# Shorter key loads with a fourth buffer, routing by 8, 8, 4 and 4 tiles, and W_out's halves side by side

### What does this kernel compute?

```python
def _attn_ref(q, k, v, mem_k, mem_v):              # B=4, H=8, S=768, D=64, 8 memory keys
    ...
    for c in range(nc):                            # chunks of 32 queries
        l_start, r_end = max(0, c_start - 16), min(S, c_end + 8)
        k_full = np.concatenate([mem_k, k[:, :, l_start:r_end]], axis=2)
        v_full = np.concatenate([mem_v, v[:, :, l_start:r_end]], axis=2)
        a = softmax(scale * q_c @ k_full.T)
        out[:, :, c_start:c_end] = a @ v_full

def _moe_ref(x, ...):                              # x 3072 x 512, 8 experts, F=1024
    logits = x @ w_gate + modality_bias[modality_id]
    e_idx = argmax(logits); gate_w = softmax(logits)[e_idx]
    out[mask] = gate_w * (relu(x[mask] @ w1[e]) @ w2[e])    # for each expert e

def _moe2_ref(x, w_in, w_out):                     # 512 -> 2048 -> 512
    h = x @ w_in
    return elu(h) @ w_out
```

### What does the change do?

Each tile's key rows hold the 32 keys of a chunk, then the 8 memory keys, and so on, so that neighbouring chunks share their halo: a row has 184 keys in place of 4 times 64. There are four input buffers for three. The routes are of 8, 8, 4 and 4 tiles; the first expert is chosen after two of them (16 tiles), and x stays in 12 buffers. The first item's product takes the high parts first; the last route stands ahead of the low parts of the weights on VectorE; the first expert's W2 is loaded by SyncE's queue. W_out's high and low pieces lie next to each other, and the first two are split as soon as the last item's first layer is done. Some small copies move from VectorE to ScalarE, ScalarE's stores of the items come later in its order, and the last group's second to last piece no longer waits for the last one.

```diff
-NBUF = 3
+NBUF = 4
-ROUTE_STEPS = 14
-LOGIT_LAG = TPB + 1
-RANK_LAG = TPB + 2
-FIRST_AT = 2 * TPB + RANK_LAG + 1
-X_BUFS = 2 * TPB
+ROUTES = ((0, 8), (8, 8), (16, 4), (20, 4))
+N_ROUTES = len(ROUTES)
+R_MAX = max(n for _, n in ROUTES)
+FIRST_ROUTE = 1
+X_BUFS = 12
+ROUTE_STEPS = (14, 16, 15, 14)
+ROUTE_BASE = tuple(sum(ROUTE_STEPS[:b]) for b in range(N_ROUTES))
+ROUTE_OF = {at + t: (b, t) for b, (at, n) in enumerate(ROUTES) for t in range(n)}
+LOGITS_AT, RANKS_AT = ({at + n - 1 + lag: b for b, (at, n) in enumerate(ROUTES)} for lag in (2, 3))
+FIRST_AT = sum(ROUTES[FIRST_ROUTE]) + 3
-K_COLS = PAIRS * CPT * KEYS
+K_STEP = CHUNK + MEM
+K_ROW = K_STEP * CPT + HALO
+K_COLS = PAIRS * K_ROW
 V_COLS = CPT * PAIRS * (HD + 1)
 K_PITCH = K_COLS + Q_COLS
+QK_COLS = 2 * K_COLS + Q_COLS
...
@@ -288,8 +299,9 @@
 
 
         def k_of(g, r, c):
-            at = KEYS * (CPT * r + c)
-            return qk_in[g % NBUF].rearrange("p (h c) -> p h c", h=2)[:, :, at:at + KEYS]
+
+            at = K_ROW * r + K_STEP * c
+            return keys_in[g % NBUF][:, :, at:at + KEYS]
...
         def w_out_at(low, f):
-            at = 2 * PART + PART * low + D * f
+            at = 2 * PART + PIECE * (2 * (f // PER) + low) + D * (f % PER)
             return W[:, at:at + D]
...
-            for n in range(X_BUFS):
-                sp.wait_ge(scattered[n], 16 * (2 if n < TPB else 1))
+            for g in range(sum(ROUTES[FIRST_ROUTE])):
+                sp.wait_ge(scattered[g % X_BUFS], 16 * (g // X_BUFS + 1))
             first = sp.value_load(first_row[0:1, 0:1], min_val=0, max_val=XS_ROWS - REGION)
             for i in range(FIRST_ITEMS):
                 sp.dma_start(rows[i], xs[bass.ds(first + P * i, P), :]).then_inc(rows_loaded[i], 16)
+            for n in range(PIECES):
+                sp.dma_start(*w2_piece(w2, first_raw(PIECES + n), e, n)).then_inc(first_staged[PIECES + n], 16)
-            for n in range(TPB, X_BUFS):
+            for n in range(X_BUFS):
                 sp.wait_ge(scattered[n], 32)
...
+            for side in key_sides(3):
+                nc.gpsimd.memset(side, 0.0).then_inc(keys_zero[3], 1)
+            for h in range(2):
+                nc.gpsimd.memset(v_win[3][:, h, :], 0.0).then_inc(values_zero[3], 1)
+            index(preference, [[0, R_MAX], [-1, E]], base=E)
+            index(region_start, [[REGION, E], [0, R_MAX]])
-                for t in range(TPB):
-                    g = TPB * b + t
+                at, n = ROUTES[b]
+                for g in range(at, at + n):
...
-            for b in range(BATCH - 1):
+            for b in range(N_ROUTES):
                 scatter(b)
-
-
-            pool.wait_ge(first_known, 2)
-            e = pool.value_load(first_expert[0:1, 0:1], min_val=0, max_val=E - 1)
-            for n in range(PIECES):
-                pool.dma_start(*w2_piece(w2, first_raw(PIECES + n), e, n)).then_inc(first_staged[PIECES + n], 16)
-            scatter(BATCH - 1)
...
-            wait_alone(pool, layer2_done, items + 1, pool_seen)
+            wait_alone(pool, h_done, items * 2 + 1, pool_seen)
             for m in range(LAST_PIECES):
-                at = 2 * PART + PIECE * m
-                high, low = W[:, at:at + PIECE], W[:, at + PART:at + PART + PIECE]
+                if m == LAST_PIECES // 2:
+                    wait_alone(pool, layer2_done, items + 1, pool_seen)
+                at = 2 * PART + 2 * PIECE * m
+                high, low = W[:, at:at + PIECE], W[:, at + PIECE:at + 2 * PIECE]
...
-                if s >= RANK_LAG and (s - RANK_LAG) % TPB == 0:
-                    ranks_in((s - RANK_LAG) // TPB)
+                if s in RANKS_AT:
+                    ranks_in(RANKS_AT[s])
                 outputs(s)
                 if s == FIRST_AT:
-                    count(BATCH - 2)
+                    count(FIRST_ROUTE)
             turn_x(N_TILES - 1)
             gate(N_TILES - 2)
-            gate(N_TILES - 1)
...
-                if isinstance(i, int) and i == 0:
-                    pe.wait_ge(xT_ready, N_TILES)
-                else:
+                first = isinstance(i, int) and i == 0
+                if not first:
                     pe.wait_ge(xl_ready, i)
                 pe.wait_ge(rows_loaded[j], 16 * (use + 1))
                 for kk in range(KD):
-                    done = nc.tensor.transpose(psX[:, P * kk:P * kk + P], rows[j][:, P * kk:P * kk + P], ident)
+                    done = nc.tensor.transpose((psX0 if first else psX)[:, P * kk:P * kk + P], rows[j][:, P * kk:P * kk + P], ident)
...
-            def layer1(j, at, n, by_piece=False):
+            def layer1_first(part, low, last=False):
+
+                for n in range(2):
+                    for kk in range(KD // PIECES * part, KD // PIECES * (part + 1)):
+                        at = F * kk + BANK * n
+                        if low:
+                            end = last and kk == KD - 1
+                            done = nc.tensor.matmul(psH[:, n, :], xh[0][:, kk, :], W[:, RANK + at + HALF:RANK + at + HALF + BANK], start=False, stop=end)
+                        else:
+                            nc.tensor.matmul(psH[:, n, :], xh[0][:, kk, :], W[:, RANK + at:RANK + at + BANK], start=(kk == 0), stop=False)
+                            nc.tensor.matmul(psH[:, n, :], xl[0][:, kk, :], W[:, RANK + at:RANK + at + BANK], start=False, stop=False)
+                    if last:
+                        done.then_inc(h_done, 1)
+
+            def layer1(j, at, n):
 
                 for kk in range(KD):
-                    if by_piece and kk % (KD // PIECES) == 0:
-                        pe.wait_ge(split_done, kk // (KD // PIECES) + 1)
                     w_high = w_cols(at + F * kk + BANK * n, BANK)
...
             turn_rows(0, 0, 0)
+            gate(N_TILES - 1)
             pe.wait_ge(xh_ready, 1)
             pe.wait_ge(xl_ready, 1)
-            layer1(0, RANK, 0, by_piece=True)
-            ranks_in(BATCH - 1)
-            layer1(0, RANK, 1)
+            pe.wait_ge(split_high, 1)
+            layer1_first(0, 0)
+            ranks_in(N_ROUTES - 1)
+            pe.wait_ge(split_high, 2)
+            layer1_first(1, 0)
+            pe.wait_ge(split_done, 1)
+            layer1_first(0, 1)
+            count(N_ROUTES - 1)
+            pe.wait_ge(split_done, 2)
+            layer1_first(1, 1, last=True)
             turn_rows(1, 1, 0)
-            count(BATCH - 1)
             pe.wait_ge(xh_ready, 2)
             pe.wait_ge(xl_ready, 2)
             pe.wait_ge(h_ready, 1)
             group(n, n % 2, final=True)
+            down(n, KF2 - 2)
             pe.wait_ge(gh_ready, KF2 * (n + 1))
             pe.wait_ge(gl_ready, KF2 * (n + 1))
             for t in range(GROUP):
-                down_rows(n, KF2 - 2, t)
                 down_rows(n, KF2 - 1, t).then_inc(row_done, 1)
...
@@ scalar engine
+                of = psX0 if isinstance(i, int) and i == 0 else psX
+                nc.scalar.activation(xh[j].rearrange("p k s -> p (k s)"), of[:, :], ACT.Copy).then_inc(xh_ready, 1)
+                nc.scalar.activation(tags[:, bass.ds(2 * i, 2)], rows[j][:, D:ROW], ACT.Copy).then_inc(tags_ready, 1)
 
...
+                nc.scalar.activation(y[:, D:D + 1], tags[:, bass.ds(2 * i + 1, 1)], ACT.Copy).then_inc(id_ready, 1)
+                act.wait_ge(id_ready, i + 2)
                 dst = act.value_load(item_dst[0:1, bass.ds(i, 1)], min_val=0, max_val=N_TOK)
                 act.dma_start(ys[bass.ds(dst, P), :], y).then_inc(y_stored, 16)
 
             act.sem_inc(y_stored, 16)
...
                 if s >= 1:
                     copy_xT(s - 1)
-                if s >= LOGIT_LAG + 1 and (s - LOGIT_LAG - 1) % TPB == 0:
-                    weigh((s - LOGIT_LAG - 1) // TPB)
+                if s - 1 in LOGITS_AT:
+                    weigh(LOGITS_AT[s - 1])
                 if s + 1 < N_TILES:
                     exponents(s + 1)
             copy_xT(N_TILES - 1)
 
 
+            high_x(0, 0)
             high_w(0)
-            high_x(0, 0)
+            weigh(N_ROUTES - 1)
             high_w(1)
-            weigh(BATCH - 1)
             relu(0, 0, 0)
             high_w(2)
             relu(0, 0, 1)
@@ -887,11 +921,11 @@
 
 
             def item(i, j):
+                store(i - 2)
                 relu(i, j, 0)
                 high_h(i - 1)
                 relu(i, j, 1)
                 high_x(i + 1, 1 - j)
-                store(i - 1)
 
             act.wait_ge(dst_known, 1)
             items = items_of(act)
@@ -899,7 +933,6 @@
             relu(2, 0, 0)
             relu(2, 0, 1)
             high_x(3, 1)
-            store(1)
             with act.Fori(1, N_ITEMS // 2 + 1) as m:
                 with act.If(2 * m + 1 < items):
                     item(2 * m + 1, 1)
@@ -912,9 +945,11 @@
                 nc.scalar.activation(gxh[j][:, :, P * t:P * t + P], psGX[t % 2][:, :].rearrange("p (k s) -> p k s", k=KD), ACT.Copy).then_inc(gxh_ready, 1)
 
```

(133 more changed lines are left out.)

17 lines of the change are left out of this document (5 added, 12 removed).

### Where does the old version spend its time?

The page is one execution under the profiler, slowest core; times in us unless marked ns, Lnnn a source line. Parts: engine busy times, 40 slices in busy tenths (PEclk is TensorE's granted clock), DMA queues, the critical chain, the costliest instruction groups (busy, mean ns, idle before and its releaser), DMA issues.

```text
span 1056.3 us, 16496 instructions
## 1 busy us (share of the span) xinstructions
PE 988.2 (94%) x5904; PEld 809.6 (77%) x5905; DVE 466.1 (44%) x844; ACT 259.3 (25%) x405; POOL 175.5 (17%) x122
## 2 busy tenths in 40 slices
PE   5988677999999999996899999999999999999995
PEld 4877555788888888885688888888888888888884
DVE  5765564422222322224754545454454545445442
ACT  2433331222222222222122223222222222222220
POOL 3022225600064640003700100010010001001001
PEclk9999878999999999999999999999999999999998
DMA  7999837411143341111201101010110101001001
GB/s 258 334 339 322 295 102 218 163 49 40 40 129 120 98 141 40 42 68 52 88 1 40 40 1 41 1 40 1 41 40 0 40 0 40 0 0 40 1 1 40
DMA packets 29773, 88.26 MB, mean 84 GB/s; under 512 B 4512, under 2 KB 4512, under 8 KB 29728
## 3 DMA queue, kind: packets, MB, share of 16 engines
q1 hardware_dynamic: 16432, 49.27, 14.0%
q0 software_dynamic: 8736, 31.49, 8.7%
q10 hardware_dynamic: 4560, 6.88, 1.7%
HBM read 66.08 MB, written 21.54 MB: 83 GB/s over the span
## 4 chain that ended last, share of the span: by engine, by line
PE 83%; DMA 6%; DVE 5%; SPq 2%; issue 2%; ACT 2%; POOL 1%; ACTq 0%; DVEq 0%; POOLq 0%
PE duo L759 8%; PE duo L760 8%; PE duo L761 8%; PE duo L639 4%; PE duo L640 4%; PE duo L641 4%; PE solo L655 4%; PE solo L657 4%; PE solo L656 4%; PE solo L767 4%; PE duo L769 4%; PE duo L767 4%; PE duo L768 4%; PE solo L769 4%; PE solo L768 4%; DMA W_plain<-in_qk 3%
## 5 line engine op out<-in xcount | busy, mean ns | idle before, releaser
L759 PE MATMUL duo<-mem_r,W 128*128 128x512 f32 x384 | 154.4, 402 | 6.3 <-DVE mem L1258 6.3
L760 PE MATMUL duo<-mem_r,W 128*128 128x512 f32 x384 | 152.3, 397 | 0.0
L761 PE MATMUL duo<-mem_r,W 128*128 128x512 f32 x384 | 151.6, 395 | 0.0
L928 ACT ACTIVATE mem<-mem 128x512 f32<-128x512 f32 x96 | 60.7, 632 | 292.6 <-DVE mem L1253 292.6
L1253 DVE TENSOR_SCALAR mem<-duo 128x512 f32<-128x512 f32 x96 | 66.4, 691 | 132.2 <-PE duo L761 131.5
L510 POOL DMA_INDIRECT out<-staging,mem x24 | 23.4, 974 | 503.6 <-DVE staging L1244 499.0
L1260 DVE TENSOR_TENSOR mem_r<-mem,mem_r 128x512 fp32r<-128x512 f32 x96 | 69.0, 719 | 66.9 <-ACT mem_r L930 66.9
L639 PE MATMUL duo<-W,mem_r 128*128 (+1 forms) x208 | 86.9, 418 | 5.9 <-DVE mem_r L1092 3.5
L930 ACT ACTIVATE mem_r<-mem 128x512 fp32r<-128x512 f32 x96 | 60.6, 632 | 127.9 <-DVE mem L1258 127.9
L759 PEld LDWEIGHTS duo<-mem_r,W 128*128 128x128 f32 x384 | 72.7, 189 | 24.1 <-issue 7.9
L842 ACT ACTIVATE mem<-duo 128x512 f32<-128x512 f32 x52 | 31.1, 598 | 234.2 <-PE duo L641 234.2
(11 more groups left out here) (185 smaller groups left out, 1559.9 us busy)
## 6 DMA issues: line engine op xcount, KB each, us to landing
W_plain<-in_qk SPq DMA_DIRECT2D x48, 384.0 KB, 5.5
W_plain<-in_v SPq DMA_DIRECT2D x48, 260.0 KB, 4.9
staging<-in_moe_w POOLq DMA_DIRECT2D x8, 1024.0 KB, 6.9
mem<-xs SPq DMA_DIRECT2D x27, 257.0 KB, 2.7
ys<-mem ACTq DMA_DIRECT2D x26, 256.5 KB, 3.7
mem<-ys SPq DMA_DIRECT2D x6, 1026.0 KB, 5.4
staging<-in_moe_w_in POOLq DMA_DIRECT2D x4, 1024.0 KB, 6.5
staging<-in_moe_w_out POOLq DMA_DIRECT2D x4, 1024.0 KB, 6.3
```

What stands on the lines that cost most here:

```text
L759: nc.tensor.matmul(psA[f % 2], w_in_at(0, kk, f), gxh[j][:, kk, :], start=(kk == 0), stop=False)
L760: nc.tensor.matmul(psA[f % 2], w_in_at(0, kk, f), gxl[j][:, kk, :], start=False, stop=False)
L761: done = nc.tensor.matmul(psA[f % 2], w_in_at(1, kk, f), gxh[j][:, kk, :], start=False, stop=(kk == KD - 1))
```

### What were the times without the change?

| What | Number |
|---|---|
| Median time | 1060.23 us |
| Profiled execution, its span | 1058.07 us, 1056.3 us |
| TensorE busy (PE) | 988.2 us, 94% |
| VectorE, ScalarE, GpSimd busy | 466.1, 259.3, 175.5 us |
| Key and query loads (in_qk) | 48 of 384.0 KB |
| Value loads (in_v) | 48 of 260.0 KB |
| TensorE on the attention's last tile until | 124.3 us |
| Two attention steps (L579) begin at | 99.26 and 102.99 us |
| First item: rows turned, first product (L623, L639) | 134.04, 136.59 us |
| Third item: first product (L639) | 176.97 us |
| VectorE's addition of -1 (L1256), mean of 96 | 0.540 us |

### Faster or slower?

Faster: a run takes 2.9% less time than it did.

The changed kernel takes 1030.20 us (median of four runs, 1029.66 to 1032.42) against 1060.88 us beside it: 30.7 us less, a ratio of 0.9714 with a 95% interval of 0.9694 to 0.9734. The profiled execution took 1030.18 us, its span is 1028.4 us against 1056.3.

What follows compares the result with a forecast made beforehand. TensorE, busy for 94% of the span, was taken to lose its time at the seams. Gains of 4 + 8 + 2 + 2 + 3 = 19 us gave 1041 us, range 1030 to 1053.

Steps and rivals of the forecast that it cites:

- the seams: Where TensorE, busy for 94% of the span, loses time; the change was expected to act at three: attention, first items, last stage.
- Attention: TensorE waits 9.6 us for keys and queries; shorter key rows and a fourth buffer, less scatter waits, gain about 4 us net.
- two waits for the reuse of the twelve buffers: Attention: tiles 12 and 20 wait for a scatter placed about 7.5 us earlier, while one takes 8.92 us to land.
- eight stalls of 3 us each: Strongest way to a slower kernel: scatters land late behind queued loads, eight tiles stall VectorE, 1065 us; chance of slower 0.06.
- The first item: TensorE waits 9.8 us for sorted rows; choosing the expert from 16 tiles, two steps earlier, brings 8 us, high parts first about 2.
- Taking the high parts first: First items: beginning with the high parts, before any subtraction, brings about 2 us.
- The third item: The padding stands on its chain; the last route ahead of the weights' low parts brings perhaps 2 us.
- The padding: At 161.03 us, on the chain to the third item; the last route's new place keeps it from taking back the gain.
- The last stage: GpSimd's splitting of W_out slows VectorE from 494.5 to 522.7 us, TensorE idles 8.4 us; splitting half earlier returns about 3 us.
- the item loop: Expected to stay as it is, since TensorE hardly waits there; no gain counted.

### Why was the prediction right, and where its terms were off?

The forecast was 1041 us, with 1030 to 1053 as the range; the kernel takes 1030.2, 30.7 us less than before and not 19. The direction and the seams were right; the sizes were not. The sum was 11 us short, and the time lies only 0.2 us inside the range.

**The main cause is the loads of keys: shorter rows together with the fourth buffer.** With these alone the kernel before went from 1059.1 to 1047.8 us, 11.3 of the 30.7 us. TensorE's waits for keys fell from 9.6 to 2.6 us and the attention's last outputs came 9.6 us earlier. Taken out of the changed kernel (three buffers, long keys), they cost 16.0 us: 1046.2 for 1030.2. No other single part that was tested is worth more than 5 us.

**Attention, forecast 4 us, measured 11.1: this is the term that was mis-sized.** Two more executions of the same attention code ended it 9.0 and 5.3 us earlier than before, so the size is itself uncertain. The forecast began with the 9.6 us of waits for keys and left 4 of them. Part of what it took off are two waits for the reuse of the twelve buffers in which a tile's rows x stand until GpSimd has scattered them (8.92 less 7.5 us each); for the rest it gives no working. What the runs showed in its place:
- The reuse cost little. The 8.92 us is the landing of the last scatter of a group, and tiles 12 and 20 wait for the first one. Of the second route's eight in the changed kernel the first took 6.2 us and the last 9.51. The time left is shorter too, 5.2 us for tile 12 and 6.1 for tile 20 in place of 7.5; VectorE's waits for scatters sum to 0.2 us. It is a near thing: in another execution of the same attention code the first scatter took 7.0 us, VectorE waited 2.1 us at tile 12, TensorE's granted clock dropped to its lower level, 32 output products took 1.96 us for 1.09, and the attention ended 5.8 us later, 5.1 of them lost within two tiles. But eight stalls of 3 us each, and with them 1065 us, came in no run.
- It counted only the waits. After the waits of 2.06 and 3.75 us for keys before the change the granted clock was 0.71 from 65 to 70 us and 0.66 from 95 to 100, part of the time at the lower of its two levels (1.2 for 2.4 GHz). From 50 to 100 us it was 0.93 before and 1.00 after, and TensorE's busy time rose from 41.6 to 48.0 us.
- It left out the start: the first tile's products begin 1.2 us earlier (10.92 for 12.14 us). Part of this may be chance, as the same code began at 12.04 us in another execution.

**What the fourth buffer does.** The DMA engines are 0.96 to 0.98 busy from 50 to 100 us before the change, which looks like a limit by bytes, and shorter keys like the cure. But with short keys and three buffers the changed kernel took 1041.0 us, 10.8 above the full change. There a load of keys took 11.15 us to land while eight scatters were on the way, where the median from 20 to 100 us is 4.9. The DMA engines were full during that load (1.00); TensorE waited for it, its granted clock fell, and only then, from 80 to 85 us, were they 0.08 busy, with no free buffer to load into. With four buffers the loads beside the scatters are slow as well (7.9 us at the median, the engines 0.99 busy), but TensorE doesn't wait for them. So under routes of eight tiles the loads must be far enough ahead to ride out the scatters, and an average share near 1.0 doesn't show this. Whether a load is slow there for the bytes that it shares the engines with, or for the order in which they are served, isn't shown. Short keys make the room for that buffer: four of 4064 columns fill 16,256 of 16,384, four with long keys would need 18,560. With three buffers the short keys alone moved the median by 5.2 us (1046.2 to 1041.0), with runs that overlap. The shares of bytes and buffer under the old routes weren't separated.

The Trainium skill's page DMA: Bandwidth & Descriptors (Queues, rings and completion order) says that each DMA engine takes turns between the queues that have work for it. The trace agrees as far as it goes: SyncE's load slowed down from 4.9 to 11.15 us while GpSimd's scatters were queued.

**The first item, forecast 8 and 2 us, measured 7.7 together.** The wait for the sorted rows did go, from 9.75 to 0.75 us. But the choice of the first expert from 16 tiles for 18 is only half of the reason: with the old routes and all else changed, 4.7 us of wait were left. The other half goes with the order of the loads (W1 and W2 are the first expert's weights): W2's 2 MB are now loaded after the rows, which land in 2.96 us (old routes) or 3.89 us (new) for 6.4; the forecast didn't count this line of the change, and no run moved these loads alone. Taking the high parts first brought nothing ahead of the first product: from the turned rows to it it is 3.8 us after and 2.6 before. In the kernel before ScalarE made the first high part of W1 while TensorE waited for the rows. The change puts the copy of the turned rows ahead of it in ScalarE's order, so that ScalarE idles until they are turned, though both loads of W1 had landed by 109.4 us (start, duration, in brackets the idle time before):

```profile
115.15 0.60 ACT L869 ACTIVATE mem_r<-solo 128x512 fp32r<-128x512 f32 x1 [2.78 <-PE solo L633]
...
115.74 1.90 ACT L864 ACTIVATE W<-W_plain 128x2048 fp32r<-128x2048 f32 x1
```

**The third item, forecast 2, measured 0.5 us.** That is no more than the spread: from the first product to the third item's rows it is 37.4 to 37.9 us in the six runs with the new order, 37.7 and 38.1 in the two with the old. The padding left the path (TensorE waited 1.7 us for its rows before and goes straight on now), but TensorE waits 3.4 us for the second item's low part; at that place before it waited 2.0 us for the last route. VectorE itself is idle before that low part, for ScalarE's high part of the same rows, and ScalarE splits weights ahead of it, having had nothing to do until the first half of the first item was done (ScalarE, then VectorE):

```profile
126.30 0.60 ACT L874 ACTIVATE mem<-duo 128x512 f32<-128x512 f32 x1 [6.75 <-PE duo L649]
126.80 1.90 ACT L864 ACTIVATE W<-W_plain 128x2048 fp32r<-128x2048 f32 x1
...
129.07 0.60 ACT L869 ACTIVATE mem_r<-solo 128x512 fp32r<-128x512 f32 x1
```

```profile
129.77 0.69 DVE L1136 TENSOR_TENSOR mem_r<-solo,mem_r 128x512 fp32r<-128x512 f32 x1 [1.40 <-ACT mem_r L869]
```

With the low parts last that half ends late, so the new order seems to cost here what it was to bring; no run took it back.

**The last stage, forecast 3, measured 4.9 us.** The mechanism was right: VectorE is slowed by GpSimd's splitting of W_out, and with half of the splitting ahead of the last item's end TensorE's waits for VectorE there fall from 6.3 to 2.3 us. With the early start taken back, the stage takes 564.9 us, as before (564.8); with it 559.9. The slowing looks like a wait for the rest of GpSimd's instruction. GpSimd's subtraction and VectorE's addition of -1 in the kernel before (start, duration):

```profile
493.86 4.58 POOL L502 TENSOR_TENSOR W<-staging,W 128x2048 fp32r<-128x2048 f32 x1
```

```profile
495.92 2.80 DVE L1256 TENSOR_SCALAR mem<-mem 128x512 f32<-128x512 f32 x1 [0.70 <-ACT mem L928]
498.75 0.69 DVE L1258 SCALAR_TENSOR_TENSOR mem<-duo,mem 128x512 f32<-128x512 f32 x1
500.14 1.86 DVE L1260 TENSOR_TENSOR mem_r<-mem,mem_r 128x512 fp32r<-128x512 f32 x1 [0.70 <-ACT mem_r L930]
```

GpSimd ends at 498.44 and VectorE at 498.72 us, and the three slowed additions after it end 0.27 to 0.29 us behind GpSimd's too; the same addition takes 0.43 us later in the stage. The step that reads PSUM (L1258) keeps its 0.69 us. The Trainium skill's page SBUF — State Buffer (Who interferes with whom) states that VectorE and GpSimd share one pair of ports, and that it is an exclusive lock; these ends agree. Moving GpSimd's work away from VectorE's chain is what helped here.

**Not forecast: 2.1 us at the end of the item loop.** The forecast left the item loop out, as a place where TensorE hardly waits. ScalarE's stores had stood in front of a copy that TensorE waited 4.8 us for; with them later it waits 2.8 us, for another reason. With the stores put back the 4.8 us came back, and the stretch from the third item to the last stage was 2.1 us longer. The remaining 1.6 us of the 3.7 gained in that stretch weren't tested by a run; in the 50 us from the third item on TensorE's granted clock is 1.00 after and 0.93 before.

**What stays open.** The new routes without the new loads weren't run on the kernel before. With old loads and three buffers, but all else changed, the attention ended 7.2 us later than before, so whether the 3.8 us of the new routes would be a gain without the loads isn't known. The loads are worth 11.3 us on the kernel before and 16.0 us in the changed one: the parts depend on each other, and no sum of them divides up the 30.7 us. The order of the high parts and the place of W2's loads have no run of their own.

### What carries over to other kernels?

A DMA share near 1.0 over a long stretch doesn't say whether fewer bytes or one more buffer is the cure: change them one at a time, and read the share while the load that is waited for is under way, not behind it. A landing time is a number of its place: the first scatter of a group took 6.2 us and the last 9.5, and beside large loads a transfer of 257 KB took 6.4 us here, and 3.0 us when half of the large loads were queued behind it. Count a short wait on TensorE together with the products at half clock that follow it, and look at the order in which a queue is filled before looking for a faster engine.

### What did the runs show of the hardware?

- With three buffers a load of 312 KB took 11.15 us to land while eight indirect scatters of 257 KB were under way, and 4.9 us at the median from 20 to 100 us. With four buffers the loads beside the scatters took 7.9 us at the median.
- Identical attention code ended at 108.4, 110.6 and 114.2 us in three profiled executions. The last had a single wait of 2.1 us for a scatter; TensorE's granted clock fell to its lower level behind it (0.88 on average from 50 to 75 us), and 32 score products took 1.93 us for 1.05.
- VectorE's four additions beside GpSimd's subtractions ended 0.3 us after them and took 2.80 to 3.26 us; when GpSimd was idle the same addition took 0.43 us.
